# Shared mask building, low parts of x in large pieces, high products first, and an earlier key decay in an attention and mixer kernel

### Which function is being tuned?

```python
# 2 batches, 8 heads, 768 positions, head size 64; blocks of 64 positions
for b in range(nb):
    qb, kb, vb = (q[:, :, sl], k[:, :, sl], v[:, :, sl])
    intra = (qb @ kb.T) * Dmask            # Dmask[i, j] = lam**(i-j) for i >= j, else 0, one per head
    inter = (qb * lam**(pos+1)) @ kv_state
    out[:, :, sl] = intra @ vb + inter
    kv_state = lam**block * kv_state + (kb * lam**(block-1-pos)).T @ vb
x = out, heads side by side               # 2 x 768 x 512
h = relu(x.T @ w_tok1) @ w_tok2           # token mixing, 768 -> 256 -> 768
u = x + h.T
x = u + relu(u @ w_ch1) @ w_ch2           # 512 -> 1536 -> 512
u = x + real(fft(fft(x, axis=1), axis=2))
return u + relu(layernorm(u) @ w2_ch1) @ w2_ch2   # 512 -> 2048 -> 512
```

### What does the change do?

GpSimd makes the masks of heads 2, 3, 5, 6 and 7; VectorE makes that of head 4 in two parts, in its iterations 2 and 3. The low part of x leaves the loop: it is made afterwards, per batch, as one piece for heads 0 to 6 and one for head 7. The token mixing of a batch waits only for the copies, takes the two products with `xh` for both halves of the output, then waits for `xl` and takes the third. ScalarE decays the keys of head h+2 ahead of its copies of head h, and rounds the token weights in its last two iterations, each with a signal of its own.

```diff
+POOL_MASKS = [2, 3, 5, 6, 7]
...
-            for h in range(2, H):
+            for n_mask, h in enumerate(POOL_MASKS):
...
-            pool.wait_ge(tokh, 1)
+            pool.wait_ge(tok1h, 1)
...
                 if h + 2 < H:
                     decay_row(h + 2)
-                if h == 0:
                     decay_k(h + 2)
+                elif h == H - 2:
+                    act.wait_ge(s_tokw, 32)
+                    copy(t1h[:, :, :], t1raw[:, :, :]).then_inc(tok1h, 1)
+                else:
+                    copy(t2h[:, :, :], t2raw[:, :, :]).then_inc(tok2h, 1)
                 cols = slice(h * D, (h + 1) * D)
                 for b in range(B):
                     act.wait_ge(att_done, 2 * h + b + 1)
                     o = bank[out_bank(h, b)][:, 0:NC * D].rearrange("p (c e) -> p c e", c=NC)
                     copy(xh[:, NC * b:NC * (b + 1), cols], o)
                     copy(u[:, NC * b:NC * (b + 1), cols], o).then_inc(u_placed, 1)
-                if 0 < h < H - 2:
-                    decay_k(h + 2)
-                if h == 4:
-                    act.wait_ge(s_tokw, 32)
-                    copy(t1h[:, :, :], t1raw[:, :, :])
-                if h == 5:
-                    copy(t2h[:, :, :], t2raw[:, :, :]).then_inc(tokh, 1)
...
+            def x_lo(b, h0, h1):
+                cols = slice(h0 * D, h1 * D)
+                dve.wait_ge(u_placed, 2 * (h1 - 1) + b + 1)
+                tiles = slice(NC * b, NC * (b + 1))
+                return minus(xl[:, tiles, cols], u[:, tiles, cols], f(xh[:, tiles, cols]))
...
                 states(h)
                 if h == 1:
                     decay_q(1)
-                x_lo(h - 1)
                 if h + 1 < H:
                     decay_q(h + 1)
-            x_lo(H - 1)
-            dve.wait_ge(tokh, 1)
+                if h == 2:
+                    decay_mask(4, 0, 4)
+                if h == 3:
+                    decay_mask(4, 4, 7)
+            for b in range(B):
+                x_lo(b, 0, H - 1)
+                x_lo(b, H - 1, H).then_inc(xl_ready, 1)
+            dve.wait_ge(tok2h, 1)
...
             for b in range(B):
-                pe.wait_ge(xl_ready, 2 * (H - 1) + b + 1)
+                pe.wait_ge(u_placed, 2 * (H - 1) + b + 1)
                 for m in range(KT):
                     cols = slice(m * L, (m + 1) * L)
                     for c in range(NC):
-                        last = mm3(bank[KT * b + m][:, :], t1h[:, c, cols], t1l[:, c, cols],
-                                   xh[:, NC * b + slot(c), :], xl[:, NC * b + slot(c), :], c == 0, c == NC - 1)
+                        mm(bank[KT * b + m][:, :], t1l[:, c, cols], xh[:, NC * b + slot(c), :], start=(c == 0),
+                           stop=False)
+                        mm(bank[KT * b + m][:, :], t1h[:, c, cols], xh[:, NC * b + slot(c), :], start=False, stop=False)
+                pe.wait_ge(xl_ready, b + 1)
+                for m in range(KT):
+                    cols = slice(m * L, (m + 1) * L)
+                    for c in range(NC):
+                        last = mm(bank[KT * b + m][:, :], t1h[:, c, cols], xl[:, NC * b + slot(c), :], start=False,
+                                  stop=(c == NC - 1))
                     last.then_inc(g_done, 1)
```

More of the change, by code:

```diff
@@ L157, in build @@
         att_done, u_placed, xl_ready = sem("attention_done"), sem("attention_in_residual"), sem("xl_ready")
-        tokh, tokl, t2l_ready = sem("tokmix_hi_ready"), sem("tokmix_t1_lo_ready"), sem("tokmix_t2_lo_ready")
+        tok1h, tok2h = sem("tokmix_t1_hi_ready"), sem("tokmix_t2_hi_ready")
+        tokl, t2l_ready = sem("tokmix_t1_lo_ready"), sem("tokmix_t2_lo_ready")
         g_done, gh_ready, gl_ready = sem("g_done"), sem("gh_ready"), sem("gl_ready")
@@ L269, in _ @@
                         steps_done += 1
-                        pool.wait_ge(pmask_ready, h - 1)
+                        pool.wait_ge(pmask_ready, n_mask + 1)
                     src = dpool[:, k % 2, :]
-            pool.wait_ge(tokh, 1)
+            pool.wait_ge(tok1h, 1)
             nc.gpsimd.tensor_tensor(t1l[:, :, :], t1raw[:, :, :], f(t1h[:, :, :]), ALU.subtract).then_inc(tokl, 1)
@@ L525, in decay_q @@
                 last.then_inc(qdec_ready, 1)
[L527 to L532, removed]
+            def x_lo(b, h0, h1):
[3 more added lines that the diff above has]
+                return minus(xl[:, tiles, cols], u[:, tiles, cols], f(xh[:, tiles, cols]))
             def mask(h):
+                if h in POOL_MASKS:
+                    dve.wait_ge(pmask_ready, POOL_MASKS.index(h) + 1)
                 if h >= 2:
-                    dve.wait_ge(pmask_ready, h - 1)
                     dve.wait_ge(att_done, 2 * (h - 1))
@@ L586, in relu_lo @@
                                                       op0=ALU.max, op1=ALU.subtract)
-            dve.wait_ge(xl_ready, 2 * H)
+            dve.wait_ge(xl_ready, B)
             for b in range(B):
```

### What did one profiled run look like?

How to read it: one execution, slowest core, us unless ns; L and a number is a source line. 1 busy time by engine, 2 the same in 40 slices (tenths; PEclk the granted TensorE clock), 3 DMA queues, 4 the chain that set the end, 5 groups by cost and what they waited for, 6 DMA issues and landing times.

```text
span 610.5 us, 8492 instructions
## 1 busy us (share of the span) xinstructions
PE 599.8 (98%) x3512; PEld 545.2 (89%) x3512; DVE 287.1 (47%) x499; ACT 187.8 (31%) x333; POOL 70.4 (12%) x120
## 2 busy tenths in 40 slices
PE   8998999999999999999999999999999999999997
PEld 6897888989999999999989999998999999999996
DVE  7997537333333484244656823365432423322223
ACT  6666122233332223222233322222332212222210
POOL 6888000210000020000000200000000000000000
PEclk9999699999999999999999999999999999999999
DMA  8780211132232211211122211112211122211302
GB/s 310 277 328 27 77 38 60 41 103 70 69 94 85 70 50 55 69 35 70 35 70 68 61 45 36 69 36 69 70 44 62 69 70 69 70 49 55 139 0 104
DMA packets 24566, 49.04 MB, mean 80 GB/s; under 512 B 3020, under 2 KB 3920, under 8 KB 24528
## 3 DMA queue, kind: packets, MB, share of 16 engines
q1 hardware_dynamic: 23808, 46.69, 22.8%
q0 software_dynamic: 576, 1.72, 0.9%
q10 hardware_dynamic: 144, 0.10, 0.0%
HBM read 45.35 MB, written 3.15 MB: 79 GB/s over the span
## 4 chain that ended last, share of the span: by engine, by line
PE 89%; POOL 8%; issue 1%; DVE 1%; DMA 0%; SPq 0%; POOLq 0%
PE banks L775 29%; PE banks L776 29%; PE banks L774 28%; POOL pwork L257 3%; POOL dpool L262 3%; PE banks L846 2%; PE banks L838 1%; DVE u L626 1%; POOL dmask L262 1%; DMA ex<-expo_dram 0%; POOL lrev L244 0%; POOL lp L245 0%; PE banks L832 0%; DVE state L558 0%; PE banks L912 0%
## 5 line engine op out<-in xcount | busy, mean ns | idle before, releaser
L776 PE MATMUL banks<-uth,wh 128*128 128x384 f32 x448 | 150.3, 336 | 0.0
L774 PE MATMUL banks<-uth,wl 128*128 128x384 f32 x448 | 150.3, 336 | 0.0
L775 PE MATMUL banks<-utl,wh 128*128 128x384 f32 x448 | 150.0, 335 | 0.0
L776 PE MATMUL banks<-wh,hh 128*128 128x512 f32 x336 | 132.0, 393 | 0.0
L775 PE MATMUL banks<-wl,hh 128*128 128x512 f32 x336 | 131.9, 393 | 0.0
L774 PE MATMUL banks<-wh,hl 128*128 128x512 f32 x336 | 131.6, 392 | 0.0
L470 DVE TENSOR_TENSOR wl<-raw,wh 128x1024 fp32r<-128x1024 f32 x56 | 68.4, 1223 | 128.5 <-ACT wh L314 128.2
L585 DVE SCALAR_TENSOR_TENSOR hl<-banks,hh 128x384 fp32r<-128x384 f32 x112 | 61.9, 556 | 92.1 <-ACT hh L437 92.1
L314 ACT ACTIVATE wh<-raw 128x1024 fp32r<-128x1024 f32 x56 | 59.2, 1059 | 139.2 <-PE banks L776 139.1
L437 ACT ACTIVATE hh<-banks 128x384 fp32r<-128x384 f32 x112 | 54.8, 491 | 141.2 <-PE banks L776 141.2
L774 PEld LDWEIGHTS banks<-uth,wl 128*128 128x128 f32 x448 | 84.1, 188 | 2.1
(11 more groups left out here) (154 smaller groups left out, 543.9 us busy)
## 6 DMA issues: line engine op xcount, KB each, us to landing
raw<-w1b_dram SPq DMA_DIRECT2D x32, 256.0 KB, 2.7
raw<-w2b_dram SPq DMA_DIRECT2D x32, 256.0 KB, 2.9
raw<-w1a_dram SPq DMA_DIRECT2D x24, 256.0 KB, 2.7
raw<-w2a_dram SPq DMA_DIRECT2D x24, 256.0 KB, 3.0
kTs<-kT_dram SPq DMA_DIRECT2D x8, 384.0 KB, 5.9
qTs<-qT_dram SPq DMA_DIRECT2D x8, 384.0 KB, 6.5
kns<-kn_dram SPq DMA_DIRECT2D x8, 384.0 KB, 6.9
vns<-vn_dram SPq DMA_DIRECT2D x8, 384.0 KB, 4.6
```

Of the source, the lines that this page charges most:

```text
L774: mm(o, ll, rh_, start=start, stop=False)
L775: mm(o, lh, rl_, start=False, stop=False)
L776: return mm(o, lh, rh_, start=False, stop=stop)
```

### How fast was the old version?

| what | us |
|---|---|
| median of 3 runs (611.92 to 612.41) | 612.26 |
| profiled execution: time, span | 612.33, 610.5 |
| PE, PEld busy | 599.8, 545.2 |
| DVE, ACT, POOL busy | 287.1, 187.8, 70.4 |
| `xl`: 16 pieces of 128x384 on DVE | 10.3 |
| a mask step on DVE (128x128), mean of ten | 0.408 |
| chain of waits: POOL's share of the span | 8% |
| granted PE clock, mean | 0.992 |

### What was predicted before the run?

TensorE was taken to set the pace, in attention and in the unbroken matrix products outside it, so only its losses in the first 80 us could be won: 2.7 + 1.2 + 5.1 = 9.0 us less, giving 603.4 us, range 601.0 to 608.6.

### What happened to the run time?

Faster: a run takes 1.4% less time than it did.

The changed kernel took 603.22 us (median of 4 executions, 602.90 to 604.61) against 612.18 us before; the ratio is 0.9858, with a 95% interval of 0.9841 to 0.9875. Four further executions in a later comparison had a median of 602.97 us (602.88 to 603.24), ratio 0.985 (0.9837 to 0.9864). The profiled execution took 603.05 us, its span is 601.2 us, and TensorE's mean granted clock in it is 0.999.

The account below looks back on a forecast made before the run.

Parts of the forecast that it names:

- three losses: TensorE's lost time in attention: waits for head 7's states and for decayed keys, and a slowed clock; 9.0 us in all.
- The clock: After the long wait TensorE's clock falls to 0.63 and 0.86 in two 10 us stretches; 5.1 us lost.
- The wait for the last head: Head 7's outputs wait 2.7 us for states that VectorE makes late, having waited for GpSimd's last mask.
- The waits for decayed keys: In attention, five key-value products wait for decayed keys, 1.2 us in all; the early key decay removes this.
- The low parts behind other work: Low parts run beside 24 products with the high part per batch, over 5 us of TensorE work, which hides them.
- The 7.9 us from mask to mask: Spacing of GpSimd's masks in attention: head 6's at 49.7 us, head 7's one period of 7.9 us later.
- near 50 us: With one mask out of GpSimd's chain, the last mask is there near 50 us, before the scores of head 7.
- The seven steps for the mask of head 4: VectorE's mask steps cost it about 3 us, less than the 9 us of low parts leaving the loop.
- The way to the other side: Mask steps on VectorE at heads 2 and 3 hold TensorE, the clock falls more: near 613.5 us; chance of slower 0.03.

Follow-up runs that it names:

- the fastest kernel: The changed kernel without the 4 filler products ahead of head 0's outputs, and with head 1's decayed queries made by GpSimd instead of VectorE: 601.63 us, ratio 0.9827.

### Why was the prediction right?

The prediction gave 603.4 us, and 603.22 us was measured. Its argument was that three losses of TensorE go together: a wait of 2.7 us for the last head of attention, 1.2 us of waits for decayed keys, and 5.1 us lost at half clock behind the long wait. All three went, so the mechanism was right. The main cause of the 9 us is that TensorE no longer waits for the last head (2.8 us), and that without this wait its clock no longer falls (4.8 us). That the time was met to 0.2 us is partly luck: between the two profiled executions the keys gave 0.4 us more and the clock 0.3 us less than was put down for them.

- **The clock, about half of the gain.** The prediction put 5.1 us on the stretch at half clock behind the long wait. When the kernel before had that wait merely filled with 11 products that nobody reads, it took 607.79 us instead of 612.15. Of these 4.4 us, 4.2 lie behind the start of head 7, with a new wait of 0.3 us for the low part of `x` working against them. In the changed kernel the 12 output products of head 7 take 2.89 us instead of 5.38, and the granted clock from 60 to 80 us is 1.00 instead of 0.63 and 0.86. This term holds, and was a little high: 4.8 us between the profiled executions. It counted as if a product took twice as long at half clock. But the 12 products took 1.86 times as long, and in the token mixing a product started every 0.43 us instead of every 0.23, which is 1.9 times. The two levels, half and full clock in the rows, are 1.2 and 2.4 GHz. The Trainium skill, "TensorE: Matmul & The Clock Gate", section "What's actually happening", says that "the default state is throttled, and activity releases the throttle"; of this the filler products, which do nothing else than keep TensorE active, show that activity keeps the clock up (1.00 from 60 to 80 us with them).
- **The wait for the last head.** The 2.7 us are gone: the changed kernel's last mask is there at 48.1 us, and head 7 starts its products at 56.95 us, right behind head 6, instead of 61.45.
- **The waits for decayed keys.** The prediction took 1.2 us from the rows. From head to head the changed kernel needs 6.35 us where the old one needed 6.67, which is 1.6 us over five heads. With the key decay put back alone the kernel took 604.53 us, 1.3 to 1.6 us more. The term was mis-sized by a few tenths, because a late start also loses the overlap with the products ahead of it: the scores take 1.61 us, and the next products start 1.54 us after them when they need not wait, but 1.85 us when they wait 0.24 us.
- **The low parts behind other work.** The prediction said that 24 products with the high part, over 5 us of TensorE work, hide the making of the low part of `x`. They did: these products ran from 60.91 to 66.48 us, and the third product followed without a wait. With this order taken back alone TensorE waited 0.3 us.
- **How the parts add up.** The split of the masks alone gave 607.51 us and the late low parts alone 608.21 us, 4.7 and 4.0 us less than before, and both together 604.53 us, 7.7 less. The earlier key decay put alone into the old kernel gave nothing (612.13 us, the wait before head 7 grew to 3.6 us); put in beside one or both of the others it gave 1.1 to 1.6 us. All three gave 603.
- **What the prediction did not see.** It gave the low parts one role, to make room on VectorE for the mask steps. They have a second: with them in the loop GpSimd's mask steps were slowed, and with them moved alone all six masks were done 2.4 us earlier (last one begun at 55.2 us instead of 57.6). The 7.9 us from mask to mask that the prediction used are the gap of the last two; over all six it was 8.2 us before, 7.9 us in the changed kernel. For this reason the last mask of the changed kernel comes at 48.1 us, not near 50 us, and the split of the masks carries less of the gain than was argued: with all six masks back on GpSimd the kernel still took 606.63 us, where the argument of the prediction gives 612. The seven steps for the mask of head 4 cost VectorE 3.5 us, not about 3, and delayed nothing.
- **The way to the other side.** The prediction's strongest rival was that VectorE, with mask steps in heads 2 and 3, holds TensorE back there. It did so only where the low parts stayed in the loop: with the masks and the keys changed but not the low parts TensorE waited 1.26 us in head 3, the clock fell to half behind it for a short stretch, and the kernel took 606.45 us. With the low parts out there was no such wait.

Of the 9.3 us between the two spans (610.5 and 601.2 us), 2.8 are the wait before head 7, 1.6 the earlier keys, 0.1 lie in the first two heads, and the remaining 4.8 are products that ran at half clock before: 2.4 in the outputs of head 7 (2.70 us to the first product of the mixing instead of 5.13), the rest in the token mixing.

### What carries over to other kernels?

Where TensorE sets the pace, price a wait by what it does to the clock behind it as well as by its length: here 2.7 us of waiting cost 4.2 to 4.8 us more. Filling the wait with products that nobody reads is a cheap way to measure that, and gives half of the gain at once. When a chain on GpSimd sets the end, look at what VectorE runs beside it before taking work out of the chain: moving half of VectorE's slowing instructions, those that make the low parts, away from it shortened this chain by over 2 us. And a wait taken away from an engine that will wait later anyway, like the one for keys put in alone, brings nothing until the later wait has gone.

### What did the runs show of the hardware?

- **A short wait can be followed by the fall of the clock too, and not each time.** With the low parts late and six masks on GpSimd, three of five executions (key decay late) and four of five (key decay early) had a mean clock of 0.992 to 0.994, the others 1.00. The profiled ones waited 0.47 us before head 7 and fell; how long the others waited no profile tells. With waits of 2.7 or 3.6 us every execution that was looked at had 0.989 to 0.994, and without a wait before head 7 the changed kernel had 0.999 or 1.00 in all eight. In three kernels a single execution fell although the wait before head 7 was filled or gone: one of seven with 18 filler products, one of five with 3, and one of four where TensorE waited 0.3 us behind head 7. The length of the wait alone does not decide it: with the masks alone the profiled execution waited 0.94 and 0.81 us for VectorE, and its mean clock was 1.00. What decides between the two outcomes at a short wait stays open.
- **GpSimd and VectorE slow each other down where both read SBUF.** GpSimd's mask instructions go from 0.40 to 0.60 us beside VectorE's low parts and query decay. The query decay takes VectorE 1.54 us a head in the kernel before, but 1.09 in the changed kernel once GpSimd has made its last mask (at 50.80 us). It is not always GpSimd that pays: VectorE's mask steps have both inputs in SBUF too, and from 27.5 to 28.9 us of the changed kernel GpSimd beside them stayed at 0.40 and 0.45 us, while a step took VectorE 0.48 us against 0.35 at its fastest. One went from 0.50 to 1.03 us beside a GpSimd instruction of the query decay.
- **The first products have two speeds as well.** In some profiled executions the 24 records of the first scores took 1.61 us, in others 2.93 or 2.94, though the granted clock in the records was 1.00 from 6 to 8 us in both. The outputs of head 0 then start 1.2 to 1.5 us later. Where TensorE sets the pace this costs time, as in the profiled execution of the fastest kernel (603.38 us where its others took 601.30 to 602.04). It was there too in the profiled executions of the kernel with the masks alone and of both kernels with all six masks and the early key decay; in these two the last mask sets when head 7 starts, and the late start is hidden. No run tells what decides it.
